# Gate logits in the looped dense tiles: sums on VectorE in place of transposes and products on TensorE

**Profile.** The page is one execution under the profiler, slowest core; times in us unless marked ns, Lnnn a source line. Parts: engine busy times, 40 slices in busy tenths (PEclk is TensorE's granted clock), DMA queues, the critical chain, the costliest instruction groups (busy, mean ns, idle before and its releaser), DMA issues.

```text
span 664.0 us, 13703 instructions
## 1 busy us (share of the span) xinstructions
PE 642.0 (97%) x4787; PEld 536.2 (81%) x4792; DVE 362.6 (55%) x1329; ACT 346.5 (52%) x1010; POOL 167.8 (25%) x211
## 2 busy tenths in 40 slices
PE   8989999999999999999999999999999988999995
PEld 4568888888888888989989989989988666777773
DVE  2867785465455534425325334334477637788971
ACT  4878876565565542333333333333456526777771
POOL 3346612222123100200001001001003175555641
PEclk9999999999999999999999999999999988999998
DMA  6558734323432046110200200200323265889870
GB/s 218 167 171 255 251 110 143 109 84 94 154 101 89 27 128 240 33 64 2 72 24 2 95 0 0 95 0 1 104 87 113 99 174 170 273 286 310 290 266 17
DMA packets 45285, 81.61 MB, mean 123 GB/s; under 512 B 6720, under 2 KB 10816, under 8 KB 45216
## 3 DMA queue, kind: packets, MB, share of 16 engines
q1 hardware_dynamic: 41232, 75.01, 34.5%
q0 software_dynamic: 3440, 4.67, 2.6%
q10 hardware_dynamic: 544, 1.05, 0.4%
HBM read 64.54 MB, written 16.94 MB: 123 GB/s over the span
## 4 chain that ended last, share of the span: by engine, by line
PE 84%; DVE 5%; issue 3%; ACT 3%; POOL 3%; DMA 0%; POOLq 0%; ACTq 0%; DVEq 0%
PE ph L1574 28%; PE px L1587 28%; PE pe_h L1687 6%; PE py L1707 5%; PE pscore L1524 3%; PE ptrans L1533 3%; PE pctx L1546 2%; PE rest_out L1755 2%; PE px L1798 1%; ACT w_hi L936 1%; POOL slot_table L772 1%; PE rest_out L1735 1%; POOL probs L764 1%; PE ph L1598 1%; PE phT L1696 1%
## 5 line engine op out<-in xcount | busy, mean ns | idle before, releaser
L1574 PE MATMUL ph<-x_hi,w_hi 128*128 128x256 f32 x576 | 166.0, 288 | 0.4 <-DVE x_lo L1205 0.4
L1574 PE MATMUL ph<-x_lo,w_hi 128*128 128x256 f32 x576 | 160.4, 279 | 0.0
L1574 PE MATMUL ph<-x_hi,w_lo 128*128 128x256 f32 x576 | 160.3, 278 | 0.0
L1302 DVE SCALAR_TENSOR_TENSOR gated<-gated,ph 128x256 f32<-128x256 f32 x144 | 60.6, 421 | 181.6 <-ACT gated L1013 181.5
L1587 PE MATMUL px<-w_hi,g_hi 128*128 128x512 f32 x288 | 117.7, 409 | 0.5 <-DVE g_lo L1311 0.4
L1574 PEld LDWEIGHTS ph<-x_hi,w_hi 128*128 128x128 f32 x576 | 108.2, 188 | 7.7 <-issue 3.3
L1587 PE MATMUL px<-w_hi,g_lo 128*128 128x512 f32 x288 | 113.6, 394 | 0.0
L1587 PE MATMUL px<-w_lo,g_hi 128*128 128x512 f32 x288 | 113.0, 392 | 0.0
L1574 PEld LDWEIGHTS ph<-x_lo,w_hi 128*128 128x128 f32 x576 | 108.7, 189 | 3.6
L1574 PEld LDWEIGHTS ph<-x_hi,w_lo 128*128 128x128 f32 x576 | 108.7, 189 | 0.0
L1013 ACT ACTIVATE gated<-ph 128x256 f32<-128x256 f32 x144 | 54.9, 381 | 95.5 <-PE ph L1574 95.3
(11 more groups left out here) (232 smaller groups left out, 971.9 us busy)
## 6 DMA issues: line engine op xcount, KB each, us to landing
more_raw<-we SPq DMA_DIRECT2D x84, 256.0 KB, 6.2
w_raw<-wf SPq DMA_DIRECT2D x32, 256.0 KB, 4.2
w_raw<-we SPq DMA_DIRECT2D x28, 256.0 KB, 4.8
vs<-vw SPq DMA_DIRECT2D x16, 384.0 KB, 3.2
qs<-qT SPq DMA_DIRECT2D x16, 288.0 KB, 3.9
ks<-kT SPq DMA_DIRECT2D x16, 288.0 KB, 4.9
xT_dram<-x_stage SPq DMA_DIRECT2D x16, 288.0 KB, 3.1
x_lo<-xT_dram SPq DMA_DIRECT2D x8, 512.0 KB, 4.0
```

The source lines that it names most:

```text
L1302: nc.vector.scalar_tensor_tensor(gated[s % 2][:, :], gated[s % 2][:, :], 1.0, ph[s % 2][:, 0:TT], ALU.add, ALU.mult).then_inc(gated_done, 1)
L1574: last = nc.tensor.matmul(ph[f % 2][:, 0:TT], up_w(w, k, f), x[p][:, k, :], start=(at == 0 and n == 0), stop=(at == KD - 1 and n == 2))
```

**Old kernel.**

| what | value |
|---|---|
| time, median of 3 runs | 665.51 us (665.3 to 666.97) |
| the profiled execution's own time | 665.62 us |
| its span in the trace | 664.0 us |
| PE busy | 642.0 us, 97% |
| DVE (VectorE) busy | 362.6 us, 55% |
| ACT (ScalarE) busy | 346.5 us, 52% |
| granted TensorE clock, tiles 4 to 7 | 1.00 |
| chain that ended last: PE | 84% |
| `more_raw<-we`, 256 KB | 6.2 us from issue to landing |
| `x_lo<-x_lo,x_hi` on DVE, 128x512 | 0.69 us |

**Reference program.**

```python
x = attention(q, k, v)                 # 2304 tokens x 512, float32
h = x @ w_in; g = h * sigmoid(1.702 * h); x2 = g @ w_out      # dense stage, 2048 wide
do_compute = x2 @ w_skip > 0           # the "skip" column
logits = x2 @ w_gate                   # 8 experts
e_idx = argmax(logits); gate_w = softmax(logits)[e_idx]
out = x2 (+ gate_w * relu(x2 @ w1[e]) @ w2[e] where do_compute)
```

**Patch.** In tiles 4 to 7, thus for the gates of tiles 3 to 6, TensorE's transposes and gate products and ScalarE's copies are gone. VectorE multiplies x2 (tokens on partitions) with a column of the weights, held in every partition, and sums along the row: two `tensor_tensor_reduce` over 128x512 in each of steps 1 to 9 (8 experts and the skip column). The column is read with a stride of nine numbers. The expert is chosen in step 10 in place of 7, ranks come in step 13 in place of 10. The spread weights (2.4 MB) are loaded at the end of tile 3, where expert 0's chunks were; those are loaded after the gate choice in step 10 of tile 7. Tiles 1 to 3 and the last are as before.

```diff
+        gate_rows_of = sb("gate_rows_of", [P, DM, E + 1], to=loop_gate)
+        gate_terms = sb("gate_terms", [P, TJ, DM], to=loop_gate)
...
         def rank_step(t):
-            return RANK_STEP - 1 if isinstance(t, int) and t == NT - 1 else RANK_STEP
+            if looped(t):
+                return RANK_STEP + 3
+            return RANK_STEP - 1 if t == NT - 1 else RANK_STEP
...
-            load_expert(0, 0)
+            sp.dma_start(gate_rows_of[:, :, :].rearrange("p d e -> p (d e)"),
+                         wg.rearrange("d e -> (d e)").unsqueeze(0).broadcast_to([P, DM * (E + 1)])).then_inc(gate_rows_in, 16)
...
                     tile_alone(i * 2 + BT + j, (BT + j) % 2)
+            sp.wait_ge(chosen_done, NT - 2)
+            load_expert(0, 0)
             store_x2(NT - 2)
...
-                    if not is_first(t) and s in T_STEPS:
+                    if not is_first(t) and not looped(t) and s in T_STEPS:
                         copy_x2T(t - 1, T_STEPS[s], ph[s % 2])
...
+            def logits_of(t, e):
+
+                if e == 0:
+                    dve.wait_ge(gate_rows_in, 16)
+                    dve.wait_ge(x2_copied_a, t + 1)
+                    dve.wait_ge(x2_copied_v, t + 1)
+                for j in range(TJ):
+                    if e > 0:
+                        dve.wait_ge(logit_summed, summed(t, e * TJ + j - 1))
+                    nc.vector.tensor_tensor_reduce(out=gate_terms[:, j, :], in0=x2[:, j, :], in1=gate_rows_of[:, :, e],
+                                                   scale=1.0, scalar=0.0, op0=ALU.mult, op1=ALU.add,
+                                                   accum_out=logits[:, j, e:e + 1]).then_inc(logit_summed, 1)
...
+                    if looped(t) and 1 <= s <= E + 1:
+                        logits_of(t - 1, s - 1)
+                    if looped(t) and s == CHOOSE_STEP:
+                        dve.wait_ge(logit_summed, summed(t - 1, TJ * (E + 1)))
+                        gate_choose(t - 1, logits)
...
-                    if not is_first(t) and s in T_STEPS:
+                    if not is_first(t) and not looped(t) and s in T_STEPS:
                         transpose_x2(t - 1, T_STEPS[s], ph[s % 2])
-                    if not is_first(t) and s == PART_STEP:
+                    if not is_first(t) and not looped(t) and s == PART_STEP:
...
-                    if not is_first(t) and s == LOGIT_STEP:
+                    if not is_first(t) and not looped(t) and s == LOGIT_STEP:
                         gate_logits(t - 1, ph[s % 2])
```

More of the change, by code:

```diff
@@ L322, in program @@
         xg_rest = [sb(f"xg_rest{i}", [P, QD], to=moe) for i in range(2)]
+        loop_gate = ExitStack()
+        gate_rows_of = sb("gate_rows_of", [P, DM, E + 1], to=loop_gate)
+        gate_terms = sb("gate_terms", [P, TJ, DM], to=loop_gate)
+        loop_gate.close()
         more_raw = sb("more_raw", [P, ERAW - RAW, CH], to=moe)
@@ L355, in program @@
         gate_w_in = sem("gate_w_in")
+        gate_rows_in = sem("gate_rows_in")
+        logit_summed = sem("logit_summed")
         table_filled = sem("table_filled")
@@ L509, in is_second, with looped, by_tensor @@
             return isinstance(t, int) and t == 1
+        def looped(t):
+            return not isinstance(t, int)
+        def by_tensor(t):
+            return t if t < BT - 1 else t - 2 * LOOP_PAIRS
+        CHOOSE_STEP = E + 2
         def rank_step(t):
-            return RANK_STEP - 1 if isinstance(t, int) and t == NT - 1 else RANK_STEP
+            if looped(t):
+                return RANK_STEP + 3
+            return RANK_STEP - 1 if t == NT - 1 else RANK_STEP
         def beside(t):
@@ L991, in copy_x2T @@
                 j, g = i // 2, i % 2
-                act.wait_ge(x2_transposed, t * 2 * TJ + i + 1)
-                wait(act, logit_parts_done, t)
+                act.wait_ge(x2_transposed, by_tensor(t) * 2 * TJ + i + 1)
+                wait(act, logit_parts_done, by_tensor(t))
                 nc.scalar.activation(x2T[:, j, 2 * g:2 * g + 2, :], px2T_in(bank), ACT.Copy).then_inc(x2T_copied, 1)
             def copy_parts(t, bank):
-                act.wait_ge(logit_parts_done, t + 1)
-                wait(act, logits_done, t)
+                act.wait_ge(logit_parts_done, by_tensor(t) + 1)
+                wait(act, logits_done, by_tensor(t))
                 nc.scalar.activation(logit_parts[:, :], pparts_in(bank), ACT.Copy).then_inc(logit_parts_copied, 1)
@@ L1025, in tile @@
                         attention(STEPS_ALONE + t * FB + s)
-                    if not is_first(t) and s == LOGIT_STEP:
+                    if not is_first(t) and s == (CHOOSE_STEP if looped(t) else LOGIT_STEP):
                         gate_exp(t - 1)
@@ L1071, in _ @@
             xe_split_hi(0, 0)
-            act.wait_ge(x2_transposed, NT * 2 * TJ - TJ)
+            act.wait_ge(x2_transposed, by_tensor(NT) * 2 * TJ - TJ)
             nc.scalar.activation(x2T[:, 0, :, :], ph[0][:, :].rearrange("p (k t) -> p k t", t=P), ACT.Copy).then_inc(x2T_copied, TJ)
@@ L1235, in copy_logits, with summed @@
             def copy_logits(t, bank):
-                dve.wait_ge(logits_done, t + 1)
+                dve.wait_ge(logits_done, by_tensor(t) + 1)
                 nc.vector.tensor_copy(logits[:, :, :], plogit_in(bank)).then_inc(logits_copied, 1)
+            def summed(t, n):
+                return (t - (BT - 1)) * TJ * (E + 1) + n
+            def logits_of(t, e):
[9 more added lines that the diff above has]
+                                                   accum_out=logits[:, j, e:e + 1]).then_inc(logit_summed, 1)
             def gate_choose(t, lg):
@@ L1321, in tile @@
                         context_part(step)
-                    if not is_first(t) and s == LOGIT_STEP:
-                        dve.wait_ge(logits_copied, t)
+                    if looped(t) and 1 <= s <= E + 1:
[3 more added lines that the diff above has]
+                        gate_choose(t - 1, logits)
+                    if not is_first(t) and not looped(t) and s == LOGIT_STEP:
+                        dve.wait_ge(logits_copied, by_tensor(t - 1) + 1)
                         gate_choose(t - 1, logits)
@@ L1361, in _ @@
             xe_split_lo(0, 0)
-            dve.wait_ge(x2_transposed, NT * 2 * TJ)
+            dve.wait_ge(x2_transposed, by_tensor(NT) * 2 * TJ)
             nc.vector.tensor_copy(x2T[:, 1, :, :], ph[1][:, :].rearrange("p (k t) -> p k t", t=P)).then_inc(last_x2T_copied, 1)
@@ L1370, in _ @@
             nc.vector.tensor_copy(first_main[:, 1:2].bitcast(F32), gather_slots[0][:, 0, 1:2].bitcast(F32)).then_inc(first_main_done, 1)
-            dve.wait_ge(logits_done, NT)
+            dve.wait_ge(logits_done, by_tensor(NT))
             gate_choose(NT - 1, plogit_in(px2[1]))
@@ L1560, in up_bank_free @@
                 wait(pe, gated_done, t * FB + f - 1)
-                if not is_first(t) and f == LOGIT_STEP + 2:
-                    pe.wait_ge(logits_copied, t)
+                if not is_first(t) and not looped(t) and f == LOGIT_STEP + 2:
+                    pe.wait_ge(logits_copied, by_tensor(t - 1) + 1)
                 if not is_first(t) and f == rank_step(t) + 2:
@@ L1608, in gate_logits @@
             def gate_logits(t, bank):
-                pe.wait_ge(logit_parts_copied, t + 1)
+                pe.wait_ge(logit_parts_copied, by_tensor(t) + 1)
                 for j in range(TJ):
@@ L1629, in tile @@
                     up_bank_free(t, s)
-                    if not is_first(t) and s in T_STEPS:
+                    if not is_first(t) and not looped(t) and s in T_STEPS:
                         transpose_x2(t - 1, T_STEPS[s], ph[s % 2])
-                    if not is_first(t) and s == PART_STEP:
+                    if not is_first(t) and not looped(t) and s == PART_STEP:
                         if isinstance(t, int) and t == 1:
                             pe.wait_ge(gate_w_in, 16)
-                        pe.wait_ge(x2T_copied, t * 2 * TJ)
+                        pe.wait_ge(x2T_copied, by_tensor(t - 1) * 2 * TJ + 2 * TJ)
                         gate_parts(ph[s % 2])
-                    if not is_first(t) and s == LOGIT_STEP:
+                    if not is_first(t) and not looped(t) and s == LOGIT_STEP:
                         gate_logits(t - 1, ph[s % 2])
@@ L1814, in _ @@
             e_up(0, 0, 0, range(2))
-            pe.wait_ge(x2T_copied, (NT - 1) * 2 * TJ + TJ)
+            pe.wait_ge(x2T_copied, by_tensor(NT - 1) * 2 * TJ + TJ)
             pe.wait_ge(last_x2T_copied, 1)
```

**Predicted.** The prediction took TensorE to bound tiles 4 to 7: 665.5 us, less 8.7 for gate work removed, plus 1.2 for lateness of VectorE's results, gave 658.0 us, between 655.5 and 663.5.

**Effect.** Slower: a run takes 1.2% more time than it did.

The changed kernel took 673.93 us (median of 4 runs, 671.6 to 675.31) beside 666.19 us for the kernel before, a ratio of 1.0119 with a 95% interval of 1.0099 to 1.0139: slower by 7.7 us, where 658.0 was forecast.

A forecast was written before the change was run, and what follows sets the result against it.

The forecast's parts named there:

- the price of the reduce: VectorE, steps 1 to 9 of tiles 4 to 7: 0.77 us for one reduce, 1.54 us for a step's two.
- the way to a slower kernel: Stride-nine weight reads double the reduce's 0.69 us; VectorE's step 4.24 us, kernel about 707 us; slower by over 0.3%: 0.10.
- 0.08 us for reading the sum: VectorE's reduce: reading the sum adds 0.08 us to the 0.69 us of a 128x512 operation.
- 2.18 us of gate work: TensorE, steps 0 to 9 of tiles 4 to 7: gate costs 2.18 us a tile; removing it saves 8.7 us.
- the 0.3 us a tile allowed for lateness: Tiles 4 to 7: nine steps late by 0.1 us each use up 0.75 us slack; allowance 1.2 us in all.
- TensorE bounds these tiles: Tiles 4 to 7: TensorE is busy without a gap at clock 1.00, so every product removed shortens the end.
- VectorE's round just fits under TensorE's step: Tiles 4 to 7: VectorE needs 2.86 us, or some 2.7 with overlap, just the length of a 2.76 us step.
- the loads are off the path: Spread weights have most of tile 3; expert 0's chunks have 14 us of tile 7 plus three steps, against 6.2 us landing.

**Why the prediction was wrong.**

**The main cause.** VectorE's reduce over 128x512 reads weights that lie nine numbers, 36 bytes, apart, and took 1.134 us instead of the 0.684 us that it takes with the weights side by side. With that layout alone changed, the kernel took 653.83 us instead of 673.93, against 666.09 before. Two reduces a step make VectorE's round 3.36 us, above the 2.76 us of a step of TensorE; for nine steps of each looped tile VectorE sets the pace, and TensorE waits for `g_lo`, the result of VectorE that its next products read.

**The step that failed** was the price of the reduce. VectorE's round was put at 1.32 us from `gated` to the end of `g_lo` and 1.54 us for two reduces, 2.86 us or some 2.7 with overlap, just the length of a step; it measured 3.36. The price came from "a 128x512 operation on VectorE took 0.69 us in the table, so I estimate 0.77 us for one". The row behind it was of operands that lie side by side. The row for the same operation (0.28 us on 128 columns, in the attention) was so too, and neither says anything of a read with gaps. The gap was named, as the way to a slower kernel, and priced there at twice the time and 707 us. The operation measured 1.66 times, its 0.08 us for reading the sum added nothing (two reduces started 1.06 us apart), and the round came to 3.36 us and not to the 4.24 us of that price.

**The sum with the measured price.** Nine steps at 3.36 instead of 2.76 us add 5.4 us a tile. Before, `g_lo` was ready 0.75 us ahead of TensorE's first product with it (328.53 and 329.28 us in tile 5), so that much lateness costs nothing and comes off, and so do the 2.18 us of gate work taken from TensorE: 5.4 - 0.75 - 2.18 = 2.5 us a tile, against 49.3 - 46.6 = 2.7 measured (11.0 us for four tiles). The term of the forecast that this replaces is the 0.3 us a tile allowed for lateness: it should have been 5.4 - 0.75 = 4.65 us. With it the forecast would have been 665.5 - 8.7 + 18.6 = 675.4 us; 673.93 was measured. That this is so near is partly luck: the looped tiles lost 11.0 us and not 9.9, and the work around them gained what isn't in the sum.

**What was right.** That TensorE bounds these tiles and the gate costs it 2.18 us a tile: with the weights side by side the four tiles took 178.3 instead of 186.3 us, 2.0 each. That VectorE's round just fits under TensorE's step: with that layout it left 0.21 us of wait, and at most 0.2 of the 0.3 us a tile set aside for lateness were needed. The read of the sum, priced at 0.08 us, added nothing: two side-by-side reduces started 0.61 us apart. That the loads are off the path: the spread weights were issued at 246.1 us, early in tile 3 and not at its end, and landed 10.6 us later, 27 us ahead of the first reduce. And the later load of expert 0 alone left the kernel at 665.78 us (ratio 0.9988 to 1.0007), with its looped tiles at 186.3 us.

**What hid in the busy time.** TensorE's busy time hardly shows the loss. These are the looped tiles in the windows view of before: length, then busy time of TensorE (PE), its weight loads (PEld), VectorE (DVE), ScalarE (ACT) and GpSimd (POOL), the granted clock, the DMA share and GB/s:

```profile
281.90:468.20 186.30, 186.30 (x1254) 166.06 (x1253) 73.08 (x229) 64.38 (x165) 8.82 (x8) 1.00 0.09 32
```

and of the changed kernel:

```profile
281.50:478.80 197.30, 187.96 (x1174) 164.23 (x1173) 146.02 (x369) 58.46 (x145) 8.88 (x8) 1.00 0.15 51
```

Fewer products (1174 records instead of 1254), yet more busy time, 188.0 us, and 9.3 us idle. With the weights side by side the same work took 178.3 us, so 19.0 us were lost to waiting. About half of it isn't shown as idle: at one such wait the starts of two products lie 0.62 us apart (343.21 and 343.83) instead of the 0.11 us of products without a wait, but only 0.35 us is marked idle, since the record of the product ahead runs on for 0.28 us. The length of a tile tells it, the busy share doesn't.

**What stays open.** Not all of the looped tiles' 11.0 us arrived at the end: the median rose by 7.7 us, since the work behind tile 8 was faster, in the profiled pair by 4.4 us. The windows view shows a part of where. Before, two stretches behind tile 8:

```profile
534.40:540.40 6.00, 3.58 (x54) 2.65 (x55) 2.04 (x3) 1.64 (x4) 5.03 (x7) 0.76 0.46 53
...
554.40:559.40 5.00, 5.00 (x24) 3.70 (x26) 2.35 (x5) 2.31 (x6) 4.12 (x7) 0.66 0.17 18
```

and the same stretches, as far behind tile 8, of the changed kernel:

```profile
544.80:550.80 6.00, 3.58 (x71) 2.69 (x70) 2.04 (x3) 1.93 (x5) 5.00 (x7) 1.00 0.50 53
...
564.80:569.80 5.00, 5.00 (x46) 3.25 (x45) 4.76 (x9) 3.77 (x8) 3.45 (x5) 1.00 0.58 73
```

A mean granted clock of 0.76 and 0.66 says that TensorE was at 1.2 GHz for a part of these stretches before, and at 2.4 GHz throughout after. Before, it was idle for 2.4 of the 6 us of the first, and for 2.4 of the 5 us ahead of the second. After, it was idle for the same 2.4 us in the first and the clock did not fall, so the idle time there alone doesn't explain it.

Nor does the place of the gate logits decide it. The first stretch in the changed kernel with `scalar_tensor_tensor` as VectorE's operation:

```profile
545.77:551.77 6.00, 3.51 (x56) 2.76 (x58) 2.04 (x3) 1.61 (x4) 5.00 (x7) 0.78 0.48 53
```

The length of what follows tile 8 goes with the clock of the execution:

| kernel (one profiled execution each) | mean clock of the run | clock in the first stretch | behind tile 8 |
|---|---|---|---|
| before | 0.992 | 0.76 | 149.65 us |
| before, expert 0 loaded later | 0.994 | 0.83 | 147.9 us |
| changed, `scalar_tensor_tensor` | 0.994 | 0.78 | 147.4 us |
| changed, weights side by side | 0.995 | 0.85 | 146.8 us |
| changed, both of these | 0.997 | 1.00 | 146.3 us |
| changed | 0.997 | 1.00 | 145.25 us |
| changed, weights two to four apart | 0.997 | 1.00 | 145.3 us |

An estimate: at half the clock one of two microseconds of TensorE's work is lost, so 0.005 less of mean clock over 664 us is worth 0.005 x 664 = 3.3 us, most of the 4.4 us of the profiled pair. That execution of the changed kernel is the fastest of its four (671.6 us; the others, at 0.994 and 0.995, took 673.84 to 675.31), so the medians differ less by the clock than the pair does.

The kernels with the logits on VectorE have the higher clocks more often: on one chip a run's mean was 0.994 to 0.997 in them and 0.991 to 0.994 in the two with all logits on TensorE, the one with the later load among them; on another chip the ranges overlap (0.993 to 0.997 and 0.992 to 0.995). The kernel with the weights side by side likewise gained 12.3 us, and not the 8.0 us of its looped tiles. Whether the logits of tiles 3 to 6 cause this, more than 60 us earlier, was not tried and stays open.

**What to carry to other kernels.**

Price an operation by a row whose operands lie as its own will: here the same operation on the same shape took 0.68 us with float32 weights one or two numbers apart, 0.85 at three, 1.07 at four and 1.13 at nine. When an engine's new work is to fit just under another's step, the layout of its operands decides which of them sets the pace, so lay a table that is read often in the order of the reading, even if its load needs another copy. And compare the length of a stretch between two kernels, not the busy time of the engine that bounds it.

**What the runs showed of the hardware.**

VectorE's read of float32 from SBUF lost nothing at a distance of two numbers (0.68 us for 512), 0.17 us at three, 0.39 us at four and 0.45 us at nine, with the other operand side by side, and it did so alike for two instructions (a median of 1134 ns each at nine). The Trainium skill, "Advanced Engine Details and Errata", section "SBUF Cachelines", says that SBUF has lines of 16 bytes and "Need at least two hits on a cacheline to absorb SRAM access latency". By that rule two numbers apart are free, four apart pay in full, and three apart pay in part, and the trace agrees, at 0.68, 1.07 and 0.85 us. The page gives no size for the penalty. The measured one is 57% at four apart and 66% at nine; the rule doesn't tell these two distances apart, and no run shows where the last 0.06 us come from.
